# Attention and two feed-forward layers in one kernel: the first head's split and copies, the order of its loads, and the place of the first gate products

**Trace summary.** One profiled execution on the slowest core, in us unless ns is written; L12 is line 12 of the kernel. 1 busy time (PEld: TensorE's weight loads), 2 busy tenths in 40 slices (PEclk: granted clock), 3 DMA queues, 4 the chain that ended last, 5 costly groups with the idle time before them and its releaser, 6 DMA issues.

```text
span 891.1 us, 14921 instructions
## 1 busy us (share of the span) xinstructions
PE 847.9 (95%) x4832; PEld 788.8 (89%) x4832; DVE 548.2 (62%) x728; ACT 405.5 (46%) x705; POOL 373.0 (42%) x463
## 2 busy tenths in 40 slices
PE   4699999999999899999999999999999999999998
PEld 3588888888888699999998998989999999988987
DVE  3589998999899858888005434436888601534333
ACT  2487778777877834443223222233443322322222
POOL 3345455454562635545433332334445534322321
PEclk9899999999999999999999999999999999999999
DMA  3323232323233201221222112114221121222111
GB/s 88 89 72 89 63 88 71 88 62 86 73 78 86 57 24 54 63 65 46 60 76 72 62 55 71 59 58 132 71 71 41 53 72 60 71 70 71 47 59 71
DMA packets 75974, 61.12 MB, mean 69 GB/s; under 512 B 6576, under 2 KB 66480, under 8 KB 75952
## 3 DMA queue, kind: packets, MB, share of 16 engines
q1 hardware_dynamic: 75952, 60.85, 23.6%
HBM read 45.10 MB, written 3.15 MB: 54 GB/s over the span
## 4 chain that ended last, share of the span: by engine, by line
PE 80%; DVE 8%; ACT 5%; issue 4%; DMA 1%; POOL 1%; SPq 0%; DVEq 0%; ACTq 0%; POOLq 0%
PE psum L1011 21%; PE psum L1013 21%; PE psum L1012 21%; PE psum L852 7%; PE psum L966 4%; DVE pt_lo L677 3%; ACT prob L501 2%; PE psum L940 2%; PE psum L943 2%; DVE negmax L687 2%; DVE qb L699 2%; ACT pt_hi L510 2%; PE psum L868 1%; DVE xf L732 0%; DMA kb<-kt 0%
## 5 line engine op out<-in xcount | busy, mean ns | idle before, releaser
L433 POOL TENSOR_TENSOR w_lo<-w_raw,w_hi 128x1024 fp32r<-128x1024 f32 x74 | 177.5, 2398 | 265.6 <-ACT w_hi L547 265.5
L1011 PE MATMUL psum<-x_hi,w_hi 128*128 128x384 f32 x640 | 214.9, 336 | 1.7 <-DVE gf L816 1.7
L1013 PE MATMUL psum<-x_hi,w_lo 128*128 128x384 f32 x640 | 214.4, 335 | 0.0
L1012 PE MATMUL psum<-x_lo,w_hi 128*128 128x384 f32 x640 | 214.1, 335 | 0.0
L547 ACT ACTIVATE w_hi<-w_raw 128x1024 fp32r<-128x1024 f32 x74 | 78.5, 1061 | 173.3 <-PE psum L1013 173.2
L787 DVE RECIPROCAL expg<-expg 128x768 f32<-128x768 f32 x24 | 118.9, 4952 | 40.2 <-ACT expg L594 40.2
L1011 PEld LDWEIGHTS psum<-x_hi,w_hi 128*128 128x128 f32 x640 | 120.2, 188 | 4.4 <-issue 2.3
L1012 PEld LDWEIGHTS psum<-x_lo,w_hi 128*128 128x128 f32 x640 | 120.2, 188 | 1.3
L1013 PEld LDWEIGHTS psum<-x_hi,w_lo 128*128 128x128 f32 x640 | 120.2, 188 | 0.0
L501 ACT ACTIVATE prob<-psum,rbias,rscale 128x768 f32<-128x768 f32 x96 | 95.2, 992 | 38.2 <-POOL rbias L405 35.4
L677 DVE TENSOR_TENSOR pt_lo<-psum,pt_hi 128x384 fp32r<-128x384 f32 x192 | 97.9, 550 | 14.6 <-ACT pt_hi L510 12.3
(11 more groups left out here) (71 smaller groups left out, 1431.0 us busy)
## 6 DMA issues: line engine op xcount, KB each, us to landing
w_raw<-moe_w_in SPq DMA_DIRECT2D x30, 256.0 KB, 2.7
w_raw<-moe_w_out SPq DMA_DIRECT2D x30, 256.0 KB, 2.9
ka<-kt SPq DMA_DIRECT2D x32, 192.0 KB, 2.9
w_raw<-moe_w_gate SPq DMA_DIRECT2D x24, 256.0 KB, 3.0
w_raw<-moe_w_val SPq DMA_DIRECT2D x24, 256.0 KB, 3.3
w_raw<-moe_w_out SPq DMA_DIRECT2D x32, 192.0 KB, 2.6
raw<-q SPq DMA_DIRECT2D x16, 192.0 KB, 2.4
raw<-k SPq DMA_DIRECT2D x16, 192.0 KB, 2.5
```

Source lines behind the costliest of these rows:

```text
L433: nc.gpsimd.tensor_tensor(w_lo[:, slot, :], w_raw[:, slot, :], w_hi[:, slot, :].bitcast(fp32), ALU.subtract).then_inc(wlo_ok, 1)
L1011: nc.tensor.matmul(dst, ah, bh, start=first and n == 0, stop=False)
L1012: nc.tensor.matmul(dst, ah, bl, start=False, stop=False)
L1013: ins = nc.tensor.matmul(dst, al, bh, start=False, stop=last and n == len(pairs) - 1)
```

**Starting point.**

| what | value |
|---|---|
| time, median of 3 runs | 892.85 us (892.05 to 893.02) |
| the profiled execution: its time / its span | 892.87 us / 891.1 us |
| TensorE busy | 847.9 us (95%) |
| VectorE / ScalarE / GpSimd busy | 548.2 / 405.5 / 373.0 us |
| mean granted TensorE clock | 0.994 of full speed |
| first gate product of the feed-forward part starts | 317.2 us into the span |

**Task.**

```python
# q, k, v: (2, 8, 768, 64); proj: (64, 6)
q_bits = (einsum('bhsd,dk->bhsk', q, proj) > 0)
k_bits = (einsum('bhsd,dk->bhsk', k, proj) > 0)
mask = q_bucket[:, :, :, None] == k_bucket[:, :, None, :]   # buckets: the 6 bits as a number
scores = where(mask, scale * matmul(q, k.transpose(0, 1, 3, 2)), -1e9)
attn = exp(scores - max(scores)); attn = attn / (sum(attn) + 1e-9)
x = matmul(attn, v)            # heads side by side: (1536, 512)
g = x @ w_gate; x = (g * (1 / (1 + exp(-g))) * (x @ w_val)) @ w_out
h = x @ w2_in;  out = (max(h, 0) + alpha * min(h, 0)) @ w2_out
```

**Change tried.** VectorE instead of GpSimd splits q and k of the first head; its copies `qb`, `ka`, `kb` are made by GpSimd, VectorE and ScalarE instead of four DMAs. The two small `proj` loads are issued by ScalarE's queue. Each of q, k and v has a semaphore of its own, for its arrival and, in the load of a later head, for the slot that it overwrites. GpSimd cuts v of head 0 first and has half of the zeroing of `qb` and `kb`. The transposes of head 0 wait for the identity alone and no longer for the constants. Of the first gate chunk (24 matmuls) one half is issued in step 4 and one in step 5 of the last head.

```diff
--- before.py
+++ after.py
@@ -138,10 +138,14 @@
         const_in = sem("const_in")
         alpha_in = sem("alpha_in")
         const_ok = sem("const_ok")
+        ident_ok = sem("ident_ok")
         zeros_ok = sem("zeros_ok")
         pool_step = sem("pool_step")
         pool_turn = sem("pool_turn")
-        raw_in = [sem(f"raw_in{n}") for n in range(2)]
+        q_in = [sem(f"q_in{n}") for n in range(2)]
+        k_in = [sem(f"k_in{n}") for n in range(2)]
+        v_in = [sem(f"v_in{n}") for n in range(2)]
+        first_hi = sem("first_hi")
         split_hi = sem("split_hi")
         q_split = sem("q_split")
         k_split = sem("k_split")
@@ -213,13 +217,17 @@
         @block.sync
         def _(sp):
             def load_head(i, j):
-                slot = j % 2
+                slot, hd = j % 2, 2 * i + j
                 if not is_first(i, j, 2):
 
-                    sp.wait_ge(v_split, 2 * i + j - 1)
-                hd = 2 * i + j
-                for n, src in enumerate((q_d, k_d, v_d)):
-                    sp.dma_start(raw[:, slot, n, :], src[hd]).then_inc(raw_in[slot], 16)
+                    sp.wait_ge(q_split, hd - 1)
+                sp.dma_start(raw[:, slot, 0, :], q_d[hd]).then_inc(q_in[slot], 16)
+                if not is_first(i, j, 2):
+                    sp.wait_ge(k_split, hd - 1)
+                sp.dma_start(raw[:, slot, 1, :], k_d[hd]).then_inc(k_in[slot], 16)
+                if not is_first(i, j, 2):
+                    sp.wait_ge(v_split, hd - 1)
+                sp.dma_start(raw[:, slot, 2, :], v_d[hd]).then_inc(v_in[slot], 16)
 
             def word(x):
                 return x.bitcast(fp32)
@@ -269,11 +277,7 @@
                     weights(b, c, slot, [(halves(slot, 0), in_d[j]), (w_raw[:, slot, 512:1024], out2_d[j - 1])])
 
             load_head(0, 0)
-            sp.dma_start(pr_raw[0:D, D:D + BITS], proj).then_inc(const_in, 16)
-            sp.dma_start(pr_raw[D:P, D:D + BITS], proj).then_inc(const_in, 16)
             load_head(0, 1)
-            copy_q(0, 0)
-            copy_k(0, 0)
             load_head(1, 0)
             copy_q(0, 1)
             copy_k(0, 1)
@@ -339,9 +343,13 @@
             step_ok(nc.gpsimd.memset(pr_hi[:, :].bitcast(fp32), 0.0))
             step_ok(nc.gpsimd.memset(pr_lo[:, :].bitcast(fp32), 0.0))
             nc.gpsimd.affine_select(out=ident[:, :], in_=ident[:, :], compare_op=ALU.not_equal, fill=1.0,
-                                    base=0, pattern=[[-1, P]], channel_multiplier=1)
+                                    base=0, pattern=[[-1, P]], channel_multiplier=1).then_inc(ident_ok, 1)
             step_ok(nc.gpsimd.affine_select(out=thr[:, :], in_=thr[:, :], compare_op=ALU.is_ge, fill=TINY,
                                             base=D + BITS - 1, pattern=[[0, 1]], channel_multiplier=-1))
+
+            step_ok(nc.gpsimd.memset(qb[D:P, 1, :].bitcast(fp32), 0.0))
+            step_ok(nc.gpsimd.memset(kb[D:P, 1, :].bitcast(fp32), 0.0))
+            pool.sem_inc(zeros_ok, 2)
             pool.wait_ge(const_in, 32)
             pos, negc = slice(D, D + BITS), slice(D + BITS, D + 2 * BITS)
             step_ok(nc.gpsimd.tensor_scalar(pr_raw[:, negc], pr_raw[:, pos], -1.0, 1.0, ALU.mult, ALU.mult))
@@ -370,11 +378,11 @@
 
 
             def cuts_before(i, j):
-                return 3 * (2 * i + j) + 5
+                return 3 * (2 * i + j) + 3
 
             def q_cut(i, j, count):
 
-                pool.wait_ge(raw_in[j % 2], (i + j // 2) * 48 + 48)
+                pool.wait_ge(q_in[j % 2], (i + j // 2) * 16 + 16)
                 if not is_first(i, j, 2):
 
                     pool.wait_ge(q_out, 2 * (2 * i + j) - 2)
@@ -382,12 +390,16 @@
                 cut(i, j, 0)(count).then_inc(q_split, 1)
 
             def k_cut(i, j, count):
+
+                pool.wait_ge(k_in[j % 2], (i + j // 2) * 16 + 16)
                 if not is_first(i, j, 2):
                     pool.wait_ge(k_out, 2 * (2 * i + j) - 2)
                 settle()
                 cut(i, j, 1)(count).then_inc(k_split, 1)
 
             def v_cut(i, j, count):
+
+                pool.wait_ge(v_in[j % 2], (i + j // 2) * 16 + 16)
                 if not is_first(i, j, 2):
 
                     pool.wait_ge(av_ok, 2 * (2 * i + j - 2) + 2)
@@ -433,22 +445,28 @@
                 nc.gpsimd.tensor_tensor(w_lo[:, slot, :], w_raw[:, slot, :], w_hi[:, slot, :].bitcast(fp32),
                                         ALU.subtract).then_inc(wlo_ok, 1)
 
-            q_cut(0, 0, 1)
-            k_cut(0, 0, 2)
-            q_cut(0, 1, 3)
+            v_cut(0, 0, 1)
+
+            pool.wait_ge(q_out, 2)
+            settle()
+            nc.gpsimd.tensor_copy(qb[0:D, 0, :], qa[0:D, 0, :].bitcast(fp32)).then_inc(copied[0], 16)
+            q_cut(0, 1, 2)
+
+            pool.wait_ge(k_out, 2)
+            settle()
+            nc.gpsimd.tensor_copy(ka[0:D, 0, :], kt[0:D, 0, :].bitcast(fp32)).then_inc(copied[0], 16)
+            k_cut(0, 1, 3)
             row_bias(0, 0, 0)
             row_bias(0, 0, 1)
-            k_cut(0, 1, 4)
-            v_cut(0, 0, 5)
 
             def step(i, j, t):
-                done = cuts_before(i, j) if exists(i, j + 2) else 3 * HEADS - 1
+                done = cuts_before(i, j) if exists(i, j + 2) else 3 * HEADS - 3
                 if t == 0 and exists(i, j + 2):
                     q_cut(*at(i, j + 2), done + 1)
                 if t == 1 and exists(i, j + 2):
                     k_cut(*at(i, j + 2), done + 2)
                 if t == 3 and exists(i, j + 1):
-                    v_cut(*at(i, j + 1), done + 3 if exists(i, j + 2) else 3 * HEADS)
+                    v_cut(*at(i, j + 1), done + 3 if exists(i, j + 2) else 3 * HEADS - 2)
                 if t < 2 and not exists(i, j + 1):
                     cut_w_lo(0, t)
                 if t >= 4 and j == 0 and not is_first(i, j):
@@ -563,10 +581,14 @@
                 if t >= 4 and not exists(i, j + 2) and exists(i, j + 1):
                     cut_w_hi(0, t - 4)
 
+            for half in range(2):
+                act.dma_start(pr_raw[half * D:half * D + D, D:D + BITS], proj).then_inc(const_in, 16)
             for hf in range(2):
                 q_copy(0, 0, hf, 4 + hf)
             for hf in range(2):
                 k_copy(0, 0, hf, 6 + hf)
+            act.wait_ge(k_out, 2)
+            nc.scalar.activation(kb[0:D, 0, :], kt[D:P, 0, :].bitcast(fp32), ACT.Copy).then_inc(copied[0], 16)
             exps(0, 0, 0)
 
             for u in range(2 * NT):
@@ -751,9 +773,21 @@
                     prob_lo(i, j, t, hf)
                 bits_prepared(i, j, t, 0)
 
-            nc.vector.memset(qb[D:P, :, :].bitcast(fp32), 0.0).then_inc(zeros_ok, 1)
-            nc.vector.memset(kb[D:P, :, :].bitcast(fp32), 0.0).then_inc(zeros_ok, 1)
-            dve.wait_ge(zeros_ok, 2)
+            nc.vector.memset(qb[D:P, 0, :].bitcast(fp32), 0.0).then_inc(zeros_ok, 1)
+            nc.vector.memset(kb[D:P, 0, :].bitcast(fp32), 0.0).then_inc(zeros_ok, 1)
+
+            for n, (come, done) in enumerate(((q_in, q_split), (k_in, k_split))):
+                dve.wait_ge(come[0], 16)
+                src = raw[:, 0, n, :].rearrange("p (t d) -> p t d", d=D)
+                hi, lo = split[:, 0, n, :, 0:D], split[:, 0, n, :, D:2 * D]
+                nc.vector.tensor_copy(hi, src).then_inc(first_hi, 1)
+                dve.wait_ge(first_hi, n + 1)
+                nc.vector.tensor_tensor(lo, src, hi.bitcast(fp32), ALU.subtract).then_inc(done, 1)
+
+            dve.wait_ge(k_out, 2)
+            nc.vector.tensor_copy(ka[D:P, 0, :], kt[0:D, 0, :].bitcast(fp32)).then_inc(copied[0], 16)
+
+            dve.wait_ge(zeros_ok, 4)
             dve.wait_ge(const_ok, 1)
             for hf in range(2):
                 query_bits(0, 0, hf, hf)
@@ -969,24 +1003,66 @@
                 if third == 2:
                     ins.then_inc(av_ok, 1)
 
+            def product(dst, pairs, first, last):
+
+                for n, ((ah, al), (bh, bl)) in enumerate(pairs):
+                    nc.tensor.matmul(dst, ah, bh, start=first and n == 0, stop=False)
+                    nc.tensor.matmul(dst, ah, bl, start=False, stop=False)
+                    ins = nc.tensor.matmul(dst, al, bh, start=False, stop=last and n == len(pairs) - 1)
+                return ins
+
+            def w_tile(slot, at, width=P):
+                return w_hi[:, slot, at:at + width], w_lo[:, slot, at:at + width]
+
+            def x_cols(k, hf):
+                cols = slice(hf * HALF, hf * HALF + HALF)
+                return x_hi[:, k, cols], x_lo[:, k, cols]
+
+            def up_half(b, i, s, w, hf):
+
+                slot = (CHUNKS * b + s) % 2
+                return product(psum[:, 4 * s + 2 * w + hf, 0:HALF],
+                               [(w_tile(slot, 512 * w + k * P), x_cols(KB * b + k, hf)) for k in range(KB)],
+                               True, True)
+
+            def up(b, i, s):
+
+                f, gc = 2 * i + s, CHUNKS * b + s
+
```

(58 more changed lines are left out.)

**Forecast.** The prediction took the kernel as bound by TensorE, busy for 95% of its span, with waits in the first 30 us and at the last head's end. 4.5 + 6.0 + 1.6 = 12.1 us saved gave 880.7 us, range 878 to 885.

**After the run.** The edit saved 1.6% of the run time.

The changed kernel takes 878.36 us (median of 4 runs, 877.85 to 879.02), the kernel before 892.45 us (median of 4, 892.01 to 893.02). The ratio is 0.9842, with a 95% interval from 0.9825 to 0.9859: 14.1 us, or 1.6%, faster.

The account below looks back on a forecast made before the run.

Parts of the forecast that it names:

- 4.5 us at the start: First head: VectorE's split and engine copies instead of DMAs let the scores begin some 4.5 us earlier than 16.1 us.
- 6.0 for the load wait: Third tile's row maximum, first head: GpSimd's 6.75 us wait disappears, less about 0.7 us, giving 6.0 us.
- 1.6 for the gate products: End of last head: gate products fill TensorE's idle 0.64 and 0.96 us, 1.6 us, delaying the last values a little.
- waiting for the loads one by one makes this wait disappear: Head 2's q is loaded in the first microseconds, so GpSimd's 6.75 us wait before the third bias goes.
- 0.7 us for what then binds: Third row maximum: about 0.7 us taken off the 6.75 us wait for what binds next, leaving 6.0 us.
- forecast 4.8: First transpose of head 0: at about 4.8 us, 3.2 us earlier, with VectorE splitting as soon as q is there.
- The gain of engine copies over DMAs: Before the first scores: VectorE's queue of one copy and four bit writes ends about 1.3 us before the DMA round trip.
- the bits on VectorE: Before the first scores: VectorE's queue, one copy then four writes of bits, replaces the last DMA copy's round trip.
- The way to a slower end: Gate products before last values and fuller GpSimd and VectorE queues cost more than the load wait returns: about 896 us; slower 0.02.

**Why the prediction was right, and where its reasons were not.**

The forecast was 880.7 us with a range of 878 to 885; 878.36 us was measured, 14.1 us less than before, where 12.1 had been forecast. The three terms of the sum (4.5 us at the start, 6.0 for the load wait, 1.6 for the gate products) came out at 4.77, 6.15 and 2.05 us in the profiled executions. The sum lacked a term for the granted clock; that the time still fell inside the range, 0.36 us above its lower end, is luck as far as that term goes.

**The main cause.** In the kernel before, GpSimd took up the third row maximum of the first head 6.75 us after it was there, because the cut of head 2's q stood ahead of it and waited for loads that were issued only after the cut of v of head 0. In the changed kernel it takes it up 0.19 us after. The lead of the changed kernel grows from 5.89 to 12.04 us over this one piece, the largest single part of the 15.0 us between the two profiled executions. With the loads tied together again and v of head 0 cut last again, the changed kernel took 883.61 us; with the loads tied alone it took 878.51, 5.1 us less.

**The forecast said that waiting for the loads one by one makes this wait disappear: right for the kernel before, but not the reason in the changed one alone.** I missed that the change also cuts v of head 0 first, by 7.8 us instead of 23.9. With the loads tied together again and nothing else, the time is 878.51 us: no loss. With v's cut late and nothing else, 878.39 us: no loss. With both, 883.61 us. In the kernel before, where v is cut last, single waits alone bring 5.2 us (893.0 to 887.82). So either part is sufficient, and a part taken out alone shows nothing of what the pair is worth.

**The size of this term.** I took 6.0 us, and it is 6.15 us at the third bias. My deduction of 0.7 us for what then binds was 0.60: the 0.19 us hand-over, and a maximum that comes 0.41 us later behind the second bias than it did.

**The start: "scores begin some 4.5 us earlier" was right, 4.77 us.** The first transpose is at 4.60 us (forecast 4.8), released by VectorE's split; no run puts that split back on GpSimd alone, so these 3.42 us rest on the trace. The gain of engine copies over DMAs I put at 1.3 us; with the DMAs put back the scores start 1.38 us later. What released the scores was, as forecast, the bits on VectorE, though only 0.03 us behind the last copy on GpSimd.

**What the sum lacked: the granted clock.** In the kernel before it was 0.51 from 16 to 18 us, behind 2.93 us in which TensorE waited for the copies, and 0.50 (1.2 GHz) from 31.4 to 35.5 us, behind 6.27 us of waiting. In the profiled execution of the changed kernel it is 1.00 (2.4 GHz) in every stretch that was looked at. From the first scores to the second bias the kernel before took 4.12 us and the changed one 3.00; with the four DMA copies put back, where the same eight matmuls ran at 0.50 again, it took 4.11. So these 1.12 us are the clock. From the third bias to head 1 the two kernels took 12.27 and 11.04 us, and the kernel before with single loads, with a clock of 1.00 from 31 to 36 us, took 10.86. These 1.23 us fit the clock, but the order of work there changed too, and they are not shown to be the clock alone. Together 2.35 us stand in none of my terms. The ends agree: with the DMA copies back, 1.38 us at the start became 2.4 us of time; with single loads in the kernel before, 3.75 us at the third bias became 5.2. The Trainium skill, page "TensorE: Matmul & The Clock Gate", section "Part 1: The HAM clock gate", says that TensorE's clock falls to 1.2 GHz after idling; the stretches behind 2.93 and 6.27 us of waiting agree. By that page these stretches would have been a term of the sum.

**How much of this the changed kernel gets differs by execution.** With v's cut late, the clock was 0.50 from 12 to 18 us though TensorE had waited only 1.80 us. With the gate products put back behind the last head, a kernel whose start is that of the changed one, it was 0.52 from 16 to 19 us, behind waits of 1.75 and 2.15 us; in the changed kernel's profiled execution waits of 1.41 and 2.16 us were followed by 1.00. The three other executions of the changed kernel had mean clocks of 0.996 to 0.998 and took 0.35 to 1.17 us longer than the profiled one. What decides it was not found. So the 15.0 us between the traces go with the fastest execution of the changed kernel, and the 14.1 us between the medians are what the change is worth.

**The gate products: forecast 1.6 us, 2.05 us in the traces, and 1.75 us by the run with them put back behind the last head (880.26 us, beside 878.51 on the same chip).** I added up the idle times of 0.64 and 0.96 us. An idle time is counted from the modelled end of the matmul before, while matmuls that do not wait start before that end (0.18 us apart, 0.34 us long in the rows): from start to start the two steps shrank from 0.97 to 0.18 and from 1.46 to 0.25 us, 2.0 us together. The late values, ahead of which the 24 gate matmuls are now issued, hold nothing up: the last split of x runs from 308.08 to 309.69 us, and TensorE's 24 value products, begun at 306.29 us and 0.175 us apart, last until about 310.5.

**The way to a slower end (gate products ahead of the last values, and longer queues on GpSimd and VectorE) did not occur, save for 0.4 us.** GpSimd still stood 0.74 us before the first bias, waiting for the maximum. But with v's cut late the scores start at 10.96 instead of 11.36 us: VectorE's copy then takes 0.55 us, and 0.95 in the changed kernel, where a copy on GpSimd runs beside it.

Sum by the traces: 4.77 to the scores, 1.12 to the second bias, 6.15 to the third, 1.23 to head 1, -0.18 up to the last head, 2.05 in the last head: 15.14 us. The timed medians are 14.1 us apart; the profiled run of the changed kernel is the fastest of its four, that of the kernel before lies 0.4 us above its median.

**What to carry to other kernels.**

A load that one semaphore ties to its neighbours waits for the last of their slots; where a cut that nobody needs yet stands in that chain, either let each load wait for its own slot or do that cut early. To find what such a change is worth, undo both ways at once: undoing one shows nothing (878.51 and 878.39 us), both cost 5 us. The Trainium skill, page "DMA: Bandwidth & Descriptors", section "Rules for kernel authors", advises to issue a DMA early and wait on it late; this case agrees only where the wait was on the path (issuing q's load at 7.73 instead of 4.48 us cost nothing, at 16.13 us with v's it cost 5.1).

When a wait of TensorE like those here (2.9 to 6.3 us) is taken away, look at the granted clock right behind it, and price the matmuls there at the higher level as well: here 1.4 us of waiting saved became 2.4, and 3.75 became 5.2. Look at it in more than one execution: here the same start of the program ran at 1.00 in one and at 0.52 for 3 us in another. A low clock costs only where TensorE is what the rest waits for: in the kernel before with single loads it was 0.50 from 16 to 25 us, and yet the third maximum was there at 23.52 us, 2.1 us before GpSimd was free for it.

**What the runs showed of the hardware.**

- At the very start the granted clock reads 1.00 while the matmuls run at half that pace: from 7.51 to 9.43 us of the changed kernel sign products of 384 columns start 0.32 us apart (7.51, 7.83, 8.15), 1.2 columns per ns, in a stretch with a clock of 1.00; later ones start 0.17 to 0.18 us apart. With v's cut late this pace was reached at 8.12 us already. In the first microseconds the pitch of the rows has to be read, not the clock.
- The granted clock of one stretch differs between executions of the same instructions: 1.00 and 0.52 from 16 to 19 us of the changed kernel and of the one that differs from it only in the last head. Four executions of the kernel with tied loads had mean clocks of 1.000, 0.998, 0.998 and 0.994 and took 877.86, 878.29, 878.73 and 880.35 us.
- Copies of 64 partitions x 768 elements take 0.82 us on GpSimd (to the same partitions), 0.84 on ScalarE and, on VectorE, 0.55 with no GpSimd copy beside it and 0.95 with one (both to the other 64 partitions). In three executions VectorE's copy ended 0.41 to 0.42 us behind the GpSimd copy that ran beside it. The last DMA that they replace took 3.62 us from its issue, behind 1.1 us of issuing two others.
- The two proj loads, issued on ScalarE's queue from 0.74 us on instead of fourth and fifth on SyncE's at 2.13 us, came in for GpSimd at 5.34 us against 5.43. In the five other executions with this order of issue they came at 4.23 to 5.09 us. Asking 1.4 us earlier brought 0.09 to 1.2 us; what delayed them was not tried.
